# Attention and two feed-forward layers on one core: the transpositions of scaled rows move ahead of those of the probabilities

**Profiler page.** How to read it: one execution, slowest core, us unless ns; L and a number is a source line. 1 busy time by engine, 2 the same in 40 slices (tenths; PEclk the granted TensorE clock), 3 DMA queues, 4 the chain that set the end, 5 groups by cost and what they waited for, 6 DMA issues and landing times.

```text
span 491.0 us, 8319 instructions
## 1 busy us (share of the span) xinstructions
PE 479.6 (98%) x3138; PEld 415.2 (85%) x3138; DVE 312.6 (64%) x677; ACT 269.5 (55%) x483; POOL 194.1 (40%) x188
## 2 busy tenths in 40 slices
PE   8999999999999999989999999999999999999997
PEld 7666666787998998989998998898898889889985
DVE  3688778278635435465788779778666766676450
ACT  2688787156626426455664555466536654345432
POOL 2799999911050025182044493344213422240000
PEclk9999999999999999999999999999999999999999
DMA  9999994000100000300041122121224212210003
GB/s 217 196 197 224 222 256 156 0 1 0 45 0 1 0 2 0 121 8 2 3 170 43 51 79 87 48 82 44 86 85 172 83 47 86 77 52 7 37 1 128
DMA packets 52091, 38.28 MB, mean 78 GB/s; under 512 B 34140, under 2 KB 44380, under 8 KB 51548
## 3 DMA queue, kind: packets, MB, share of 16 engines
q1 hardware_dynamic: 52052, 37.76, 29.2%
HBM read 34.60 MB, written 3.15 MB: 77 GB/s over the span
## 4 chain that ended last, share of the span: by engine, by line
PE 82%; POOL 8%; DVE 5%; issue 2%; ACT 2%; DMA 0%; POOLq 0%; DVEq 0%; ACTq 0%
PE bank L1435 9%; PE bank L1434 9%; PE bank L1433 9%; PE bank L1417 8%; PE bank L1418 8%; PE bank L1416 8%; PE bank L1388 4%; POOL vblocks L527 4%; PE bank L1390 4%; PE bank L1389 4%; PE bank L1206 3%; PE bank L1208 3%; PE bank L1207 3%; PE bank L1294 2%; PE bank L1265 2%
## 5 line engine op out<-in xcount | busy, mean ns | idle before, releaser
L639 POOL TENSOR_TENSOR wraw<-wraw 128x256 f32<-128x256 f32 x64 | 78.3, 1224 | 134.7 <-DMA wraw<-in_w_in 130.8
L1435 PE MATMUL bank<-vhi,g_lo 128*128 128x512 f32 x192 | 76.1, 396 | 0.0
L1418 PE MATMUL bank<-yhi,wlo 128*128 128x384 f32 x224 | 74.9, 334 | 0.0
L1433 PE MATMUL bank<-vhi,g_hi 128*128 128x512 f32 x192 | 74.6, 389 | 0.0
L1434 PE MATMUL bank<-vlo,g_hi 128*128 128x512 f32 x180 | 71.0, 394 | 0.0
L1417 PE MATMUL bank<-ylo,whi 128*128 128x384 f32 x210 | 70.6, 336 | 0.0
L1416 PE MATMUL bank<-yhi,whi 128*128 128x384 f32 x210 | 70.1, 334 | 0.0
L1088 DVE TENSOR_TENSOR wlo<-wraw,whi 128x896 fp32r<-128x896 f32 x30 | 40.8, 1396 | 10.6 <-ACT whi L786 10.5
L1388 PE MATMUL bank<-lnt_hi,wout_hi 128*128 128x384 f32 x128 | 45.6, 357 | 0.9 <-DVE lnt_lo L1065 0.9
L632 POOL TENSOR_SCALAR ln<-ln,st 128x1024 f32<-128x1024 f32 x10 | 14.0, 1410 | 77.9 <-DVE st L1052 77.9
L1390 PE MATMUL bank<-lnt_lo,wout_hi 128*128 128x384 f32 x128 | 43.1, 337 | 0.0
(11 more groups left out here) (136 smaller groups left out, 1022.7 us busy)
## 6 DMA issues: line engine op xcount, KB each, us to landing
wraw<-in_w_in SPq DMA_DIRECT2D x32, 256.0 KB, 2.9
vraw<-in_w_out SPq DMA_DIRECT2D x15, 512.0 KB, 3.3
vblocks<-in_v SPq DMA_DIRECT2D x15, 256.0 KB, 4.9
kraw<-in_k SPq DMA_DIRECT2D x16, 192.0 KB, 6.3
qraw<-in_q SPq DMA_DIRECT2D x16, 192.0 KB, 4.3
out<-osb SPq DMA_DIRECT2D x12, 256.0 KB, 2.1
vw<-in_v SPq DMA_DIRECT2D x7, 384.0 KB, 6.8
win_raw<-in_w_in SPq DMA_DIRECT2D x4, 512.0 KB, 5.7
```

The costliest lines, as they stand in the source:

```text
L639: pool.tensor_tensor(w[:, :, dst, :], w[:, :, x, :], w[:, :, y, :], ALU.subtract).then_inc(w2in_sums, 1)
L1418: last = pe.matmul(dst, wlo[s][:, i, wb, :], yhi[b][:, yb, i, :], start=False, stop=(i == KH - 1), skip_group_check=True)
L1433: pe.matmul(dst, g_hi[:, n % GSLOTS, cols], vhi[s][:, odd, :], start=first, stop=False)
L1435: last = pe.matmul(dst, g_lo[:, n % GSLOTS, cols], vhi[s][:, odd, :], start=False, stop=final)
```

**Old kernel.**

| | before |
|---|---|
| median of three runs | 493.23 us |
| profiled execution, own time | 493.05 us |
| its span | 491.0 us |
| TensorE busy | 479.6 us (98%) |
| VectorE busy | 312.6 us (64%) |
| ScalarE busy | 269.5 us (55%) |
| GpSimd busy | 194.1 us (40%) |
| granted TensorE clock, mean | 1.0 |

**Reference program.**

```python
k_sum = k.reshape(B, H, nb, block, D).max(axis=3)
v_sum = v.reshape(B, H, nb, block, D).mean(axis=3)
scores_l = scale * np.matmul(q, k.transpose(0, 1, 3, 2))
mask_l = np.abs(pos[:, None] - pos[None, :]) < window
scores_s = scale * np.einsum('bhsd,bhnd->bhsn', q, k_sum) + np.log(block)
a = softmax([where(mask_l, scores_l, -1e9), scores_s])
x = a @ concat([v, v_sum])                      # rows (b, s), columns (h, d)
h = x @ w_in;  solu = h * softmax(h);  ln = layernorm(solu) * g_ln
y = ln @ w_out                                  # 1536 x 512
out = elu(y @ w2_in) @ w2_out
```

**Patch.** In the loop over steps, the conditional call of `turn_x` goes from the end of the step to the place in front of `turn_probs`. Its condition, the function itself and the programs of the other engines stay as they are.

```diff
                 if UNITS <= u < UNITS + 4:
                     rows_product((u - UNITS) // 2, (u - UNITS) % 2)
+                if u >= X_LAG and (u - X_LAG) % TG == TG - 1:
+                    turn_x((u - X_LAG) // TG)
                 if u >= T_LAG and u - T_LAG < UNITS:
                     turn_probs(u - T_LAG)
                 if u == 2:
                     prep_k(1)
                 if u >= PV_LAG and u - PV_LAG < UNITS:
                     attend(u - PV_LAG)
-                if u >= X_LAG and (u - X_LAG) % TG == TG - 1:
-                    turn_x((u - X_LAG) // TG)
```

**Forecast.** TensorE was taken to set the pace in steady attention: about 1.0 us for each of eleven groups plus 0.7 for the first, 11.7, less 1.2 of GpSimd waits, +10.5, trimmed a little to 503.0 us, range 498.0 to 506.0.

**Effect.** Run time went up by 2.3%.

| | before | after |
|---|---|---|
| median | 493.15 us (6 runs) | 504.43 us (6 runs) |
| ratio, 95% interval | | 1.0231 (1.0208 to 1.0254) |
| profiled execution, own time | 493.05 us | 504.24 us |
| its span | 491.0 us | 502.2 us |
| TensorE busy | 479.6 us | 478.3 us |

A forecast was written before the change was run, and what follows sets the result against it.

The forecast's parts named there:

- single waits: TensorE's idle time in attention for ScalarE's K or Q copy: about 0.7 us in the K step, 0.4 in the Q step.
- the sum for single stalls: Twelve of the 16 groups wait for a K or Q copy; taken singly, these stalls give about 7 us.
- the stalls feed themselves: Later products delay VectorE's normalisation and scores, ScalarE's exponentials and the next copy: 5.7 us instead of 4.7 between groups.
- The eleven stretches: In attention, eleven groups behind the first stall, each forecast to take about 1.0 us more.
- the one stall that its eleven stretches do not hold: The first group's wait, forecast at 0.7 us beside the eleven groups of about 1.0 us.
- the sum: 11.7 us of stalls in attention less 1.2 us of vanished GpSimd waits: +10.5 us, of which a little less was taken.
- ScalarE's idle times within the chain: ScalarE idles at places within the 4.38 us from products' end to Q copy's end, so slightly under +10.5 us was forecast.
- GpSimd's means: Up to 56 us they bind at times; TensorE's 1.2 us of waits for them vanish in the delay.
- The other side: Split copies released sooner, the ring absorbs the waits: time stays at 493 us or falls to 492; same 0.05, faster 0.03.

**Why the prediction was right in its size, and where a step missed.**

The forecast was 503.0 us with a range of 498.0 to 506.0; 504.43 us were measured, a ratio of 1.0231 (1.0208 to 1.0254).

**Main cause.** The transpositions of scaled rows write the PSUM area from which ScalarE copies K or Q, and must wait for that copy. Behind the products, the copy was just over when their turn came: 0.2 us of wait, once, in the whole kernel. In front of the transpositions of the probabilities, the same wait stops those and the products too: 5.4 us for six K copies and 3.4 us for six Q copies. With K and Q in another bank, so that the wait has no reason, the changed kernel took 494.41 us instead of 504.43, and the old order with the same layout 493.34. So 10.0 of the 11.3 us hang on that wait by the medians, and 9.0 of 11.2 by the profiled spans.

TensorE does not pass the waiting transpositions by. Those of the probabilities at 65.46 had their data and their bank by 64.25, before the scores ended at 64.53, and start 0.36 us behind the moved ones at 65.10, never before them. This agrees with the Trainium skill, "PSUM — Partial Sum Buffer", section "Engine vs sequencer instructions", which says that TensorE's matmuls start and complete in program order.

**The size of the single waits** was forecast as 0.7 us for K and 0.4 for Q, from the end of the scores to the end of the copy. Measured are 0.88 (0.97 at the first) and 0.57. Nearly all of the difference is the 0.14 us between the end of a copy and the first transposition behind it, which the sum for single stalls had left out.

**That the stalls feed themselves** was the step that missed, in its reading though not in its number. The forecast followed the chain from the products over VectorE's normalisation and scores and ScalarE's exponentials to the next copy, and got 5.7 us from one moved group to the next; measured are 5.50 and 5.86, 5.68 in the mean. That the two agree to 0.02 us is luck. The forecast took 4.38 us from the end of the products to the end of the copy for both kinds of group, and it was 4.24 up to the Q copy and 4.60 up to the K copy; it took 0.05 us from there to the moved group, and it was 0.14; it took 1.24 us for the moved group, the other transpositions and the products, and it was 1.12, as they overlap. The eleven stretches grew by 10.9 us (9.7 plus the 1.2 us of waits for GpSimd that vanished) where 11 were forecast.

The chain in the trace does run through these engines. But one stall does not enlarge the next: with only the K groups early a pair took 1.09 us more, with only the Q groups early 0.92 us more, with both 2.03 us. The reason can be read from the timelines. The K copy ends 3.03 us after TensorE starts the scores one step before the moved group in the kernel before (70.41 to 73.44), and 3.04 us in the kernel after (67.78 to 70.82); the Q copy 2.69 us (65.82 to 68.51) and 2.68 us (62.28 to 64.96). The copy moves along with TensorE's own scores, so a delay that lies before them is not added to the next stall. Each early group costs its own net wait (0.75 for K, where 0.13 was paid before; 0.57 for Q) and about 0.33 us besides, wherever its neighbours stand.

**What the forecast did not have** is that 0.33 us. VectorE copies the probabilities before it normalises. In the new order these are transposed behind the moved group, which takes 0.52 us; the products of the next group write the PSUM bank that the normalisation still reads, and TensorE waits 0.44 us for it, 6.3 us in 14 cases. With the wait for the copies taken away this one stayed, and a pair still took 9.83 us against 9.18 in the old order. Groups 12 and 13, which wait for no copy, show it too: their three steps take 4.16 and 4.18 us, before 3.87 and 3.86. TensorE's wait is where the loss appears, but it is hardly what makes it. In a kernel in the new order that normalised constants instead, and so needed no such wait, a stretch at full clock and with an undisturbed normalisation took 5.46 us against 5.50, and TensorE sat idle 0.53 us a little later, where by the program it waits for VectorE's low part of the scaled rows. What costs is then that VectorE's copy and normalisation come later; this rests on one stretch, behind a K group, and is open for the rest.

**The last four groups** add 1.45 us, where the forecast gave 0.7 to the one stall that its eleven stretches do not hold. Groups 12, 13 and 14 come 0.29, 0.32 and 0.34 us later behind the group before than they did, for which the forecast had no term, and group 15 0.50 us.

**Taken off without ground:** the sum was 10.5 us and the forecast 9.8, because ScalarE's idle times within the chain were thought to give way. They hardly did: the part of the chain from the products to the end of the copy took 4.24 us up to the Q copy, 4.38 before, and 4.60 us up to the K copy, as before.

**GpSimd's means** were forecast to bind no longer, and 1.2 us to be saved by that. Their rows are gone from the waits of the kernel after.

**The other side**, that an earlier turn frees the split copies sooner and the loop of engines absorbs the waits, did not come about: ScalarE's copy of the transposed group still stands behind the K or Q copy and two exponentials. It starts 0.70 us after the end of the K copy in either order, and 0.75 us instead of 0.84 after that of the Q copy.

**What to carry to other kernels.**

Before an instruction is issued earlier on an in-order engine, look at when its last wait is satisfied, not at whether its data is there: the distance from its new place to that moment is lost by everything behind it, at every turn (here 0.57 or 0.88 us, twelve times; with K and Q in another bank, 10.0 of the 11.3 us came back). The work that stood between the old place and the wait was not in the way; it was what filled the wait. And look for what the displaced instructions released in turn (here VectorE's copy and normalisation, on which the next products wait), since a slack of some tenths of a microsecond there is used up by the same move. To learn whether stalls feed each other, bring about one kind at a time: here 1.09 and 0.92 us a pair alone and 2.03 together said that they do not.

**What the runs showed of the hardware.**

VectorE's multiplication of 128x384 took 0.56 us in all 16 cases with its wide operand in PSUM, in the kernel before and after. With both operands in SBUF, in the two kernels that normalised constants, it took 0.56 us at its shortest and 2.56 us at its longest, 1.24 us in a stretch in which GpSimd cast and subtracted in SBUF at the same time. The Trainium skill, "SBUF — State Buffer", section "Who interferes with whom", says that a VectorE instruction with two SBUF inputs contends with a GpSimd instruction that reads SBUF; this case's trace agrees (0.56 us beside an idle GpSimd, 1.24 beside a busy one). A stand-in operand that moves from PSUM to SBUF is therefore no neutral edit where GpSimd works.
